# Attention and two dense layers on one core: one unrolled schedule with cut dense pieces, queries and keys turned on VectorE

### What does this kernel compute?

```python
# q, k, v: (4, 8, 576, 64)
scores = scale * q @ k.T
thresh = max(scores, -1) - tau
scores = where(scores >= thresh, scores, -1e9)
attn = exp(scores - max(scores)); attn = attn / (sum(attn) + 1e-9)
x = (attn @ v).transpose(0, 2, 1, 3).reshape(2304, 512)
h = ((x @ w1) * (x @ w2)) @ w3 @ w_out      # 512 -> 1024 -> 1024 -> 512
g = h @ w_in; g = g * sigmoid(g)            # 512 -> 2048
out = g @ w_out2                            # 2048 -> 512
```

### What does the change do?

Queries and keys come in blocks of 32 by 32 with 128 bytes to a packet, are turned by one VectorE instruction per head, split by ScalarE and GpSimd, and brought to their places by four copies by DMA. The TensorE jobs `q`, `k`, `qk` and their copies on ScalarE are gone. The bias of the exponential is made on ScalarE, the threshold on VectorE. The loop and its windows are gone: one plan over slots -3 to 167 deals the dense jobs in steps of three matmuls, so that by `STEP_US` each slot holds 3.5 us of TensorE work, ahead of the turns (behind them where t is 2); scores follow the turns. Splitting of x is dealt by halves of a pair, and waits on x are by half. The last layers are unchanged.

```diff
+    TILES = HEADS * NT
+    FIRST = -3
+    LAST = TILES + 7
...
-    qk_nat, _ = place("qk_nat", [P, 2, NT, 2 * D], F32R)
+    qk_blk, _ = place("qk_blk", [P, S], F32)
+    qk_t, _ = place("qk_t", [P, S], F32)
...
-    def plan_window(b):
-        plan = {s: [] for s in range(-FIRST if b == 0 else FIRST, LAST + 1)}
...
-            if t == 0 and (b < B - 1 or h + 1 < H):
-                plan[s] += [("q", h + 1)]
-            if t == 1 and s > 0 and (b < B - 1 or h + 1 < H):
-                plan[s] += [("k", h + 1), ("qk", h + 1)]
-            if t == 2 and h >= 1:
-                plan[s] += [("pv", h - 1, 0), ("pv", h - 1, 1)]
-            room += ROOM[t]
-            while todo and done + 1 <= room:
-                done += 2 if todo[0][0] == "u" else 1
-                plan[s].append(todo.pop(0))
...
-    ROOM = (1.0, 1.0, 0.0, 2.0, 2.0)
+    STEPS = {"pv": 1, "w3t": 1, "w34": KF, "a": KX, "b": KX, "u": KF}
+    STEP_US = {"pv": 1.2, "w3t": 0.44, "w34": 0.354, "a": 0.4, "b": 0.4, "u": 0.4}
+    TURN_US, SCORE_US = 0.55, 0.53
+    ROOM_US = (3.5, 3.5, 3.5, 3.5)
...
+    def dense_stream():
+        for i in range(KF):
+            for e in range(2):
+                yield ("w3t", i, e), 3
+            for e in range(2):
+                yield ("w34", i, e), 3
+        for b in range(B - 1):
+            for job in dense_jobs(b):
+                yield job, SLOTS * (b + 1) + 5 + job[2]
+
+    def make_plan():
+        plan, done_at, spare = {}, {}, 0.0
+        stream = list(dense_stream())
+        step = 0
+        for s in range(FIRST, LAST + 1):
+            h, t = divmod(s, NT)
+            early, late = [], []
+            spare = min(spare, 0.3) + ROOM_US[min(max(s, 0) // SLOTS, B - 1)]
+            spare -= TURN_US if 0 <= s - 2 < TILES else 0.0
+            spare -= SCORE_US if 0 <= s + 2 < TILES else 0.0
+            if t in (2, 3) and 1 <= h <= HEADS:
+                early.append((("pv", h - 1, t - 2), 0, 1))
+                done_at[("pv", h - 1, t - 2)] = s
+                spare -= STEP_US["pv"]
+            while stream:
+                job, since_slot = stream[0]
+                if job[0] == "w34" and job[2] == 0 and step == 0:
+                    since_slot = done_at[("w3t", job[1], 1)] + 1
+                if s < since_slot:
+                    break
+                n = min(STEPS[job[0]] - step, int(spare / STEP_US[job[0]] + 0.5))
+                if n <= 0:
+                    break
+                spare -= n * STEP_US[job[0]]
+                (late if t == 2 else early).append((job, step, step + n))
...
     def sp_load_qk(sp, g):
         for n, src in enumerate((q_rows, k_rows)):
-            head = one_head(src, g)
-            sp.dma_start(qk_raw[:, n, 0:FULL, D:2 * D],
-                         head[0:FULL * P].rearrange("(t p) d -> p t d", p=P)).then_inc(qk_landed[n], 16)
-            sp.dma_start(qk_raw[0:REM, n, FULL, D:2 * D], head[FULL * P:S]).then_inc(qk_landed[n], 16)
+            for i in range(2):
+                row = n * D + i * SQ
+                sp.dma_start(qk_blk[row:row + SQ, :].rearrange("p (j c) -> p j c", c=SQ),
+                             src[g, :, i * SQ:(i + 1) * SQ].rearrange("(j p) c -> p j c", p=SQ)).then_inc(qk_landed, 16)
...
+    def sp_place_q(sp, g):
+        odd = g % 2
+        sp.wait_ge(qk_hi_made, g + 1)
+        sp.dma_start(q_st[0:D, odd, 0:S].bitcast(F32), k_st[0:D, odd, 1, :].bitcast(F32)).then_inc(q_placed[odd], 16)
+        sp.wait_ge(qk_lo_made, g + 1)
+        sp.dma_start(q_st[D:P, odd, 0:S].bitcast(F32), k_st[0:D, odd, 0, :].bitcast(F32)).then_inc(q_placed[odd], 16)
...
+    def pe_attention(pe):
+        for s, (early, late) in plan.items():
+            for job, first, end in early:
+                pe_piece(pe, job, first, end)
+            if tile_there(s - 2):
+                pe_transpose(pe, s - 2)
+            for job, first, end in late:
+                pe_piece(pe, job, first, end)
+            if tile_there(s + 2):
+                pe_scores(pe, s + 2)
...
+    def act_split_qk(act, g):
+        act.wait_ge(qk_turned, g + 1)
+        since(act, scores_ready, (g - 1) * NT)
+        nc.scalar.copy(k_st[:, g % 2, 1, :], qk_t[:, :]).then_inc(qk_hi_made, 1)
...
+    def act_exp(act, s):
+        m, one = rows(s), slice(s % 2, s % 2 + 1)
+        act.wait_ge(max_ready, s + 1)
+        nc.scalar.activation(exp_bias[0:m, one], row_max[0:m, one], ACT.Copy, scale=-SCALE).then_inc(bias_ready, 1)
+        act.wait_ge(bias_ready, s + 1)
...
+    def dve_turn_qk(dve, g):
+        dve.wait_ge(qk_landed, 64 * (g + 1))
+        since(dve, qk_lo_made, g)
+        nc.vector.transpose(qk_t[:, :], qk_blk[:, :]).then_inc(qk_turned, 1)
...
+    def dve_threshold(dve, s):
+        m, one = rows(s), slice(s % 2, s % 2 + 1)
+        dve.wait_ge(max_ready, s + 1)
+        nc.vector.tensor_scalar(thr[0:m, one], row_max[0:m, one], thr_add[0:m, :], None, ALU.add).then_inc(thr_ready, 1)
...
+    def pool_split_qk(pool, g):
+        pool.wait_ge(qk_hi_made, g + 1)
+        nc.gpsimd.tensor_tensor(k_st[:, g % 2, 0, :], qk_t[:, :], k_st[:, g % 2, 1, :].bitcast(F32),
+                                ALU.subtract).then_inc(qk_lo_made, 1)
...
-            pe_window(pe, 0)
-            with pe.Fori(1, B - 1) as b:
-                pe_window(pe, b)
-            pe_window(pe, B - 1)
-            for job in dense_jobs():
-                pe_job(pe, TAIL, job)
+            pe_attention(pe)
+            pe_tail(pe)
```

More of the change, by code:

```diff
@@ L232, in build_kernel @@
-    ROOM = (1.0, 1.0, 0.0, 2.0, 2.0)
[L233 to L262, removed]
+                jobs += [("a", b, half, m), ("b", b, half, m)]
@@ new lines, in build_kernel, with give_banks @@
+    plan, done_at = make_plan()
+    TAIL = dense_jobs(B - 1)
+    def give_banks():
+        pieces = [piece for s in plan for part in plan[s] for piece in part]
+        pieces += [(job, 0, STEPS[job[0]]) for job in TAIL]
+        given, used, order, open_jobs = {}, [0, 0], [0, 1], {}
+        for job, first, end in pieces:
+            if first == 0:
+                bank = next(n for n in order if n not in open_jobs.values())
+                used[bank] += 1
+                given[job] = (bank, used[bank])
+                open_jobs[job] = bank
+            if end == STEPS[job[0]]:
+                bank = open_jobs.pop(job)
+                order.remove(bank)
+                order.append(bank)
+        return given
@@ L263, in wait_job, with ended, wait_read, fixed @@
+    turn_of = give_banks()
+    def ended(s, part):
+        return [job for job, first, end in plan[s][part] if end == STEPS[job[0]]] if s in plan else []
+    def wait_job(eng, job):
+        bank, n = turn_of[job]
         eng.wait_ge(job_ready[bank], n)
-    def wait_read(eng, b, job):
-        bank, n = job_turn(b, job)
+    def wait_read(eng, job):
+        bank, n = turn_of[job]
         eng.wait_ge(bank_free[bank], n)
+    def fixed(c):
+        return isinstance(c, int)
+    def tile_there(s):
+        return 0 <= s < TILES
@@ new lines, in rows, with make_x_slots @@
+    def rows(s):
+        return REM if s % NT == FULL else P
+    def make_x_slots():
+        slots = {}
+        for b in range(B):
+            for pair in range(KX):
+                for e in range(2):
+                    at_slot = done_at[("pv", H * b + 2 * pair + 1, e)] + 1
+                    prior = ("b", b - 1, e, KF - 1) if b > 0 else ("w34", KF - 1, 1)
+                    at_slot = max(at_slot, done_at[prior] + 1)
+                    if b + 1 < B:
+                        assert at_slot < done_at[("pv", H * (b + 1) + 2 * pair, e)], (b, pair, e, at_slot)
+                    slots.setdefault(at_slot, []).append((b, pair, e))
+        return slots
@@ L278, in wait_aside @@
             eng.wait_ge(semaphore, count)
[L280 to L319, removed]
@@ L389, in sp_start, with sp_attention @@
         for n in range(2 * KX - 2):
[L390 to L394, removed]
+            sp_load_w(sp, n)
+    def sp_attention(sp):
+        sp_start(sp)
+        for s in plan:
             h, t = divmod(s, NT)
[L396 to L399, removed]
-                i, step = divmod(W34_SLOTS.index(s), 4)
-                if step == 2 and i < KF - 1:
-                    sp_load_w3(sp, i + 1)
-            if key_of(b) == 0 and s == W2_REST:
+            if s >= 0 and t == 0 and h + 1 < HEADS:
+                sp_place_q(sp, h + 1)
+            if s >= 0 and t == 1 and h + 1 < HEADS:
+                sp_swap_k(sp, h + 1)
+            if s >= 0 and t == 2 and h + 3 < HEADS:
+                sp.wait_ge(qk_turned, h + 3)
+                sp_load_qk(sp, h + 3)
+            if s >= 0 and t == 2 and h + 1 < HEADS:
+                sp_load_v(sp, h + 1)
+            for job in ended(s, 0) + ended(s, 1):
+                if job[0] == "w3t" and job[2] == 1 and job[1] < KF - 1:
+                    sp_load_w3(sp, job[1] + 1)
+                if job[0] == "u":
+                    sp_store_u(sp, job)
```

(214 more changed lines are left out.)

753 lines of the change are left out of this document (264 added, 489 removed).

### What does the profiler show before the change?

The page is one execution under the profiler, slowest core; times in us unless marked ns, Lnnn a source line. Parts: engine busy times, 40 slices in busy tenths (PEclk is TensorE's granted clock), DMA queues, the critical chain, the costliest instruction groups (busy, mean ns, idle before and its releaser), DMA issues.

```text
span 1139.9 us, 23297 instructions
## 1 busy us (share of the span) xinstructions
PE 1072.0 (94%) x7680; PEld 1013.6 (89%) x7680; DVE 584.6 (51%) x1480; ACT 532.7 (47%) x1223; POOL 551.2 (48%) x869
## 2 busy tenths in 40 slices
PE   4888886999999999999999899999999999999998
PEld 3877775999998999999999899989899898998997
DVE  3767777787876868778778541162121121121220
ACT  4665656665656656666566451332142241231320
POOL 4555557665656656666556421382241341332421
PEclk9999998999999999999999999999999999999999
DMA  7312322112121212121211030501001001001000
GB/s 248 83 46 72 84 53 60 34 43 60 38 55 41 54 48 56 38 65 29 64 40 42 22 148 22 194 13 37 10 28 37 9 28 37 9 28 37 0 19 19
DMA packets 84323, 58.41 MB, mean 51 GB/s; under 512 B 63488, under 2 KB 72192, under 8 KB 83712
## 3 DMA queue, kind: packets, MB, share of 16 engines
q1 hardware_dynamic: 84224, 57.17, 18.0%
HBM read 38.27 MB, written 9.44 MB: 42 GB/s over the span
## 4 chain that ended last, share of the span: by engine, by line
PE 52%; POOL 1%; issue 1%; DVE 1%; ACT 1%; DMA 0%; POOLq 0%; SPq 0%
PE sc_ps L593 16%; PE tr_ps L610 9%; PE trem_ps L610 9%; PE acc_ps L532 8%; PE acc_ps L544 4%; PE sc_ps L469 2%; PE acc_ps L517 2%; PE tr_ps L485 1%; PE acc_ps L499 1%; POOL g_lo L1026 0%; DMA wi_raw<-in_moe_w_in_dram 0%; PE trem_ps L487 0%; POOL wo_hi L1024 0%; POOL x_lo L996 0%; DVE pt_lo L859 0%
## 5 line engine op out<-in xcount | busy, mean ns | idle before, releaser
L1026 POOL TENSOR_TENSOR g_lo<-gate,g_hi 128x256 fp32r<-128x256 f32 x144 | 108.0, 752 | 244.7 <-ACT g_hi L798 244.6
L963 POOL TENSOR_SCALAR prob<-prob,row_inv,p_add 128x576 f32<-128x576 f32 (+1 forms) x160 | 132.4, 827 | 155.9 <-DVE row_inv L853 155.2
L789 ACT ACTIVATE sig<-sc_ps 128x256 f32<-128x256 f32 x144 | 55.3, 384 | 256.7 <-PE sc_ps L593 256.7
L532 PE MATMUL acc_ps<-x_hi,w_hi 128*128 128x288 f32 x512 | 156.4, 305 | 7.4 <-POOL x_lo L996 4.4
L593 PE MATMUL sc_ps<-u_hi,wi_hi 128*128 128x256 f32 x576 | 162.0, 281 | 1.3 <-DVE gate L934 1.3
L593 PE MATMUL sc_ps<-u_lo,wi_hi 128*128 128x256 f32 x576 | 161.6, 281 | 0.0
L593 PE MATMUL sc_ps<-u_hi,wi_lo 128*128 128x256 f32 x576 | 161.3, 280 | 0.0
L532 PE MATMUL acc_ps<-x_hi,w_lo 128*128 128x288 f32 x512 | 150.8, 295 | 0.0
L532 PE MATMUL acc_ps<-x_lo,w_hi 128*128 128x288 f32 x512 | 150.8, 294 | 0.0
L838 DVE SCALAR_TENSOR_TENSOR prob<-sc_ps,thr_bias,prob 128x576 f32<-128x576 f32 (+1 forms) x160 | 129.5, 810 | 22.3 <-ACT prob L637 16.8
L934 DVE TENSOR_TENSOR gate<-sc_ps,sig 128x256 f32<-128x256 f32 x144 | 61.0, 424 | 142.5 <-ACT sig L789 142.4
(11 more groups left out here) (105 smaller groups left out, 2700.7 us busy)
## 6 DMA issues: line engine op xcount, KB each, us to landing
k_st<-k_st SPq DMA_DIRECT2D x64, 144.0 KB, 2.5
u_dram<-u_sb SPq DMA_DIRECT2D x32, 144.0 KB, 1.8
u_raw<-u_dram SPq DMA_DIRECT2D x9, 512.0 KB, 3.9
out_dram<-o_sb SPq DMA_DIRECT2D x18, 256.0 KB, 2.0
qk_nat<-in_q_dram SPq DMA_DIRECT2D x32, 128.0 KB, 2.2
qk_nat<-in_k_dram SPq DMA_DIRECT2D x32, 128.0 KB, 2.4
v_raw<-in_v_dram SPq DMA_DIRECT2D x32, 128.0 KB, 2.2
w_row<-in_moe_w_dram SPq DMA_DIRECT2D x8, 512.0 KB, 3.6
```

The lines of the kernel that those rows point to most:

```text
L532: last = nc.tensor.matmul(acc[:, 0:HALF], w[:, kt, m * P:(m + 1) * P], x[:, kt, cols], start=(kt == 0 and w is hi and x is x_hi), stop=(kt ...
L963: nc.gpsimd.tensor_scalar(p, p, row_inv[0:m, s % 2:s % 2 + 1], p_add[0:m, :], ALU.mult, ALU.add).then_inc(normed, 1)
L1026: nc.gpsimd.tensor_tensor(g_lo[:, m, :], gate[:, m % 2, :], g_hi[:, m, :].bitcast(F32), ALU.subtract).then_inc(g_lo_made, 1)
```

### How long did it take before?

| | |
|---|---|
| runs | 1140.91, 1143.34, 1145.95 us |
| span of the profiled execution | 1139.9 us; its own time is not listed apart from the three runs |
| busy PE / DVE / ACT / POOL | 1072.0 / 584.6 / 532.7 / 551.2 us |
| TensorE on the chain that ended last | 52% of the span |
| DMA | 58.41 MB, 84323 packets, 63488 of them under 512 B |
| granted TensorE clock | 9 tenths or more in every 40th of the span but one (8) |

### Did it help?

The kernel now needs 6.5% more time.

The changed kernel takes 1217.91 us (median of 4 runs, 1216.54 to 1219.69) against 1143.3 us: ratio 1.0654, 95% interval 1.0633 to 1.0674. It is 75 us slower. All of it lies in attention: the last turn of a tile starts at 725 us (650 us before), the last layers at 810 us (734 us before), and from there to the end of the span both kernels take 405 us. In the profiled executions TensorE is busy for almost the same time, 1074.2 us against 1072.0, and idle for 1215.5 - 1074.2 = 141 us against 1139.9 - 1072.0 = 68 us. So 73 of the 75 us are idle time of TensorE.

A forecast was written before the change was run, and what follows sets the result against it. TensorE was taken to bound attention. The terms -35 - 18 + 8 + 2 made some -43 us, taken as -48 us with fewer job changes and bank waits: 1095 us, 1073 to 1118 with 8 chances in 10.

The forecast's parts named there:

- the even slots take waits away: Attention, TensorE's idle time before turns (27.7 us) and scores (13.6 us): evenly filled slots win some 15 to 20 us back.
- 3.5 us of pieces ahead of each turn: Attention slots: dense work said to stand before each turn, the ground for expecting 15 to 20 us of waits back.
- The turns of queries and keys: TensorE in attention: ten turns a head go for good, 1.1 us a head, 35 us over 32 heads.
- The empty slots: After the weights' product: about 14 slots without dense work against eight; six more such slots give back 5 to 8 us.
- The longer way of the first head: First head's queries and keys: turn, split and two copies by DMA in a row cost 1 to 2 us.
- The other side that I named: Attention: VectorE's strict order could become the bound; slots of 4.15 us would make 1157 us; slower 0.04.

### Why was the prediction wrong?

I had forecast 1095 us, 48 us faster; the kernel took 1217.9 us, 75 us slower than 1143.3.

**The cause.** Two changes of order make TensorE wait in nearly every head; its idle time grew from 68 to 141 us. First, the dense pieces stand ahead of the turns, so TensorE comes to its next piece while the accumulator bank or the low part for it is still ahead in the lists of VectorE and GpSimd. Moving them behind the turns, and nothing else, gave 1170.0 us and took away 35 us of waits for banks and low parts. Second, the copy and the sum that free the bank of the first half of pv were put behind the exponential and the low part in ScalarE's and VectorE's lists; putting them back, and nothing else, gave 1185.6 us and took TensorE's waits on that sum from 38.6 to 0.8 us. Both together gave 1127.3 us, 91 us less than the change and faster than the kernel before. Dense jobs ahead of the turns in the kernel before, in two slots of five, made it 33 us slower (1176.2 us), though there the wait that grew was another: that of the turns for the low part, from 22.9 to 40.6 us, in slots without a job ahead.

**The step that failed: "the even slots take waits away", 15 to 20 us.** The forecast looked at the waits ahead of the turns and ahead of the scores. That of the turns for the low part behaved: 22.9 us became 8.0. That of the scores for the mask grew, from 7.8 to 13.0 us. And it was not asked what the same order does to the pieces themselves: TensorE's waits ahead of them are 92.6 us in the changed kernel where they were about 15. Nor was it read that in a list kept in strict order the give-back of pv had changed its place. The forecast also spoke of 3.5 us of pieces ahead of each turn; by the plan the 3.5 us hold the turn and the scores as well (0.55 and 0.53 us), so at most some 2.4 us stand ahead. TensorE's work evened to 3.5 us a slot is no cover if the bank or low part for the next piece is not there.

**The turns of queries and keys, 35 us off.** The work is gone, but the price was not shown. I took TensorE's busy share of 135.6 in 140 us as proof that each microsecond of its work counts. Cutting six of ten turns a head from the kernel before (20.5 us of work) gave 3.8 us, at a slightly lower clock; adding 42 us of work to the changed kernel cost 11 us, and to the one with both orders undone 26 us. A head took 19.0 us before, 18.5 with both orders undone, and 18.0 when slots of 3.25 us were used in the first batch and VectorE's late jobs were put ahead of the mask too (1111.0 us). These 1.0 us are close to the 1.1 us counted, but that they are the turns' saving is not shown: VectorE's new order took away other waits as well, and it was not tried in the kernel before. The best kernel still lacks 16 us to 1095.

**The empty slots, 5 to 8 us given back.** Not shown apart: slots of 3.25 us for the first product gained 4.3 us (1127.3 to 1123.0), but waits for w_lo and time at the lower clock fell with them.

**The longer way of the first head, 1 to 2 us.** At the upper end for the first head, whose scores start at 13.94 us in place of 11.96, and not counted for the second, whose scores wait 4.6 us for the copies (1.7 us before).

**The other side that I named**, a slot of over 4 us by VectorE's strict order, is where the time ended (21.9 us a head are 4.4 us a slot), but I put it at 4 chances in 100 by VectorE's busy share. Its price was also summed too low: 160 slots of 4.15 us were set against the 650 us of attention, which hold the start and the end too, and not against 160 of 3.85 us. By the latter, 0.3 us more a slot are 48 us, not 14. The load was not the reason: cutting the new work on VectorE, ScalarE and GpSimd to 32 of 576 columns left 1218.2 us. The order of the lists was.

**The clock.** TensorE spent about 70 us at the lower level, against 11 us. A stretch there takes twice as long for the same work, so at most half of the extra 59 us is lost: an estimate of up to 30 us, which is about what the turns that are gone would have saved, and TensorE's busy time did stay the same. It is not the main cause: with pv put back alone the mean clock stayed (0.970) and 32 us were gained; the kernel before with pieces ahead lost 33 us at 0.991; and from 440 to 570 us, where the changed kernel was granted the full clock, a head still took 130 / (835 / 135) = 21.0 us against 19.0. How much of the 75 us the clock itself makes was not measured apart. The Trainium skill, in "TensorE: Matmul & The Clock Gate", section "Part 1: The HAM clock gate", says that the array runs at 1.2 GHz when idle and that activity releases it to 2.4 GHz. The trace agrees in kind: behind a wait of 2.12 us that ended at 381.62 us, matmuls start 0.24 us apart from 383.2 to 386.3 us, and 0.13 us apart again in the dense work that follows.

### What carries over to other kernels?

When pieces are reordered, list for each piece what it needs at its new place (bank, low part) and how far back in the other engines' lists that is made; filling a slot to an even length hides nothing if a piece comes before what it needs. Give a bank back early in the other engine's list: moving it ahead of the exponential and the low part gained 32 us here, and moving VectorE's late jobs ahead of the mask another 12 us. A busy share of 97% on one engine doesn't price its work: leave some of it out, or double some, and see.

### What did the runs show of the hardware?

- The turn of 128x576 fp32 in blocks of 32 by 32 took VectorE 0.77 us, against 1.1 us (by their starts) for the ten turns on TensorE. The Trainium skill, "VectorE: DVE Perf Modes", section "The three transpose paths", says that VectorE turns only such blocks; the changed kernel is laid out for that with its loads in blocks of 32 by 32, and no run here tried another size. The low part of the same tile on GpSimd took 1.42 us.
- TensorE work had a price under one in three kernels with hand-overs: 0.19 (20.5 us less work in the kernel before gained 3.8; its mean clock was lower too, 0.985 against 0.995), 0.26 (42 us more in the changed kernel cost 11) and 0.6 (42 us more with both orders undone cost 26).
- Twice as many and half as long packets for queries and keys (126292 packets in all in place of 84323) show in no direct wait of TensorE: from issue to landing the loads took 2.3 and 2.5 us (72 KB each), before 2.2 and 2.4 us (128 KB). What they cost by themselves was not tried.
